# Where the low parts of the first weights are made, and how EPS is added, in the opening of a fused attention and mixture-of-experts kernel

## The diff under test

The low parts of the first five pieces are all made on GpSimd (before, the two gate pieces among them were made on VectorE), with a semaphore of their own for the gate pieces. A tile `eps` holds EPS, set once; two of the additions of EPS read it as a second operand in place of an immediate. The lists change: VectorE takes A0 and B0 earlier and the third pair's M2 later, ScalarE makes piece 0 ahead of K1, GpSimd normalises (Q0, Q1) earlier and has W0 and W2, and TensorE gets 15 identity products in place of 7 behind the five at the start. A tile `pad_128` of 64 bytes per partition stands ahead of `h_act`; the tile `eps` has 40 bytes.

```diff
+        pad = sb("pad_128", [P, 16])
         with ExitStack() as act_in:
...
         zeros = sb("zeros", [G, P])
+        eps = sb("eps", [P, 2 * (QJ + RJ)])
...
-        FIRST_DVE = order("H0 M0 H1 A0 M1 A1 B0 M2 Q0 B1 H2 C0 Q1 A2 B2 H3 C1 M3 Q2 A3 X0 W0 C2 B3 X1 Q3 X2 C3 W2 X3")
-        FIRST_ACT = order("E0 K0 E1 E2 K1 W0 C0 D0 W1 K2 X0 C1 D1 W2 E3 X1 C2 D2 K3 W3 X2 D3 C3 W4 X3 S0")
-        FIRST_POOL = order("M0 M1 M2 Q0 Q1 W1 M3 Q2 Q3 W3 W4")
-        FIRST_PE = order("A0 Z1 A1 B0 Z1 B1 Z3 C0 Z2 A2 D0 B2 C1 X0 A3 D1 C2 X1 B3 D2 U0.0 U3.0 U1.0 X2 C3 D3 U2.0 U2.1 U2.2 U1.1 X3 "
+        FIRST_DVE = order("H0 M0 A0 H1 M1 B0 A1 Q0 B1 H2 M2 C0 Q1 A2 B2 H3 C1 M3 Q2 A3 X0 C2 B3 X1 Q3 X2 C3 X3")
+        FIRST_ACT = order("E0 K0 E1 E2 W0 K1 C0 D0 W1 K2 X0 C1 D1 W2 E3 X1 C2 D2 K3 W3 X2 D3 C3 W4 X3 S0")
+        FIRST_POOL = order("M0 M1 Q0 M2 Q1 W0 M3 W1 Q2 W2 Q3 W3 W4")
+        FIRST_PE = order("A0 Z2 B0 Z3 A1 Z2 B1 Z5 C0 Z3 D0 A2 B2 C1 X0 A3 D1 C2 X1 B3 D2 U0.0 U3.0 U1.0 X2 C3 D3 U2.0 U2.1 U2.2 U1.1 X3 "
...
             def split_piece(n):
                 raw, hi, lo, _ = piece(n)
-                if PIECES[n][0] != "gate":
+                if n < EARLY or PIECES[n][0] != "gate":
+                    done = wg_lo_early if PIECES[n][0] == "gate" else wv_lo_set if PIECES[n][0] == "val" else wo_lo_set
                     pool.wait_ge(piece_hi, n + 1)
-                    pool.tensor_tensor(lo, raw, hi.bitcast(F32), ALU.subtract).then_inc(
-                        wv_lo_set if PIECES[n][0] == "val" else wo_lo_set, 1)
+                    pool.tensor_tensor(lo, raw, hi.bitcast(F32), ALU.subtract).then_inc(done, 1)
...
+            dve.memset(eps[:, :], EPS).then_inc(dve_consts, 1)
...
-                    dve.tensor_scalar(den[:, 0:1], den[:, 0:1], EPS, None, ALU.add).then_inc(kv_step, 1)
+                    dve.tensor_tensor(den[:, 0:1], den[:, 0:1], eps[:, 0:1], ALU.add).then_inc(kv_step, 1)
...
-                    dve.tensor_scalar(stat, stat, EPS, None, ALU.add).then_inc(q_step, 1)
+                    dve.tensor_tensor(stat, stat, eps[:, 0:stat.shape[1]], ALU.add).then_inc(q_step, 1)
```

More of the change, by code:

```diff
@@ L243, in linear_attention_moe_moe @@
         raw_loaded = [sem(f"raw_loaded{i}") for i in range(3 * WP)]
-        piece_hi, wg_lo_set, wv_lo_set, wo_lo_set = sem("piece_hi"), sem("wg_lo_set"), sem("wv_lo_set"), sem("wo_lo_set")
+        piece_hi, wg_lo_early, wg_lo_set, wv_lo_set, wo_lo_set = sem("piece_hi"), sem("wg_lo_early"), sem("wg_lo_set"), sem("wv_lo_set"), sem("wo_lo_set")
         x_summed, x_hi_set, x_lo_set = sem("x_summed"), sem("x_hi_set"), sem("x_lo_set")
@@ L266, in linear_attention_moe_moe @@
         y_set, y_stored = [sem(f"y_set{c}") for c in range(YC)], [sem(f"y_stored{c}") for c in range(YC)]
-        POOL_CONSTS, DVE_CONSTS = 10, 15
+        POOL_CONSTS, DVE_CONSTS = 10, 16
         def order(text):
             return [(word[0],) + tuple(int(n) for n in word[1:].split(".")) for word in text.split()]
-        FIRST_DVE = order("H0 M0 H1 A0 M1 A1 B0 M2 Q0 B1 H2 C0 Q1 A2 B2 H3 C1 M3 Q2 A3 X0 W0 C2 B3 X1 Q3 X2 C3 W2 X3")
-        FIRST_ACT = order("E0 K0 E1 E2 K1 W0 C0 D0 W1 K2 X0 C1 D1 W2 E3 X1 C2 D2 K3 W3 X2 D3 C3 W4 X3 S0")
-        FIRST_POOL = order("M0 M1 M2 Q0 Q1 W1 M3 Q2 Q3 W3 W4")
-        FIRST_PE = order("A0 Z1 A1 B0 Z1 B1 Z3 C0 Z2 A2 D0 B2 C1 X0 A3 D1 C2 X1 B3 D2 U0.0 U3.0 U1.0 X2 C3 D3 U2.0 U2.1 U2.2 U1.1 X3 "
+        FIRST_DVE = order("H0 M0 A0 H1 M1 B0 A1 Q0 B1 H2 M2 C0 Q1 A2 B2 H3 C1 M3 Q2 A3 X0 C2 B3 X1 Q3 X2 C3 X3")
+        FIRST_ACT = order("E0 K0 E1 E2 W0 K1 C0 D0 W1 K2 X0 C1 D1 W2 E3 X1 C2 D2 K3 W3 X2 D3 C3 W4 X3 S0")
+        FIRST_POOL = order("M0 M1 Q0 M2 Q1 W0 M3 W1 Q2 W2 Q3 W3 W4")
+        FIRST_PE = order("A0 Z2 B0 Z3 A1 Z2 B1 Z5 C0 Z3 D0 A2 B2 C1 X0 A3 D1 C2 X1 B3 D2 U0.0 U3.0 U1.0 X2 C3 D3 U2.0 U2.1 U2.2 U1.1 X3 "
                          "U1.2 U0.1 U0.2 U1.3 U0.3 U2.3 U4.0 U4.1 U3.1 U3.2 U3.3 U4.2 U4.3")
@@ L946, in _ @@
             dve.tensor_copy(c_idx[:, :], c_i0[:, :]).then_inc(dve_consts, 1)
-            dve.wait_ge(dve_consts, 14)
+            dve.wait_ge(dve_consts, 15)
             dve.tensor_tensor(c_before[:, :, :], c_idx[:, None, 0:E].to_broadcast([1, E, E]),
@@ L1316, in opening @@
                 kind, f, ps = OPENING[n]
-                hi, lo, lo_set, done = (wg_hi, wg_lo, wg_lo_set, gate_summed) if kind == "gate" else (wv_hi, wv_lo, wv_lo_set, val_summed)
+                hi, lo, lo_set, done = (wg_hi, wg_lo, wg_lo_early, gate_summed) if kind == "gate" else (wv_hi, wv_lo, wv_lo_set, val_summed)
                 m, cols = f // 2, slice(P * (f % 2), P * (f % 2) + P)
@@ L1392, in tile @@
                         if u == 0:
-                            pe.wait_ge(wg_lo_set, f // 2 + 1)
+                            pe.wait_ge(*((wg_lo_set, f // 2 - 1) if f >= 4 else (wg_lo_early, f // 2 + 1)))
                         if n:
```

## The computation

```python
# attention: q, k, v are (4, 8, 576, 64)
q_s = exp(q - max(q, -1));  q_s = q_s / (sum(q_s, -1) + 1e-09)
k_s = exp(k - max(k, 2));   k_s = k_s / (sum(k_s, 2) + 1e-09)
kv = einsum('bhsd,bhse->bhde', k_s, v)
x = einsum('bhsd,bhde->bhse', q_s, kv)          # to rows: 2304 x 512
# gated layer: w_gate, w_val 512 x 1536, w_out 1536 x 512
gate = 1.0 / (1.0 + exp(-(x @ w_gate)))
x = gate * (x @ w_val) @ w_out
# routed layer: the best of 8 experts for each token, at most 576 tokens each
out[i] = gate_w[i] * (maximum(x[i] @ w1[e], 0) @ w2[e])
```

## Baseline

| | |
|---|---|
| median of 3 runs | 744.1 us |
| lowest and highest run | 742.38 and 744.54 us |
| the profiled execution's own time | 743.41 us |
| its span | 741.8 us |
| TensorE (PE) busy in the span | 726.3 us, 98% |
| VectorE (DVE) | 368.3 us, 50% |
| ScalarE (ACT) | 280.5 us, 38% |
| GpSimd (POOL) | 241.4 us, 33% |
| granted TensorE clock, mean | 0.99 |
| TensorE's share of the chain that ended last | 94% |

### One profiled run, no edit

One profiled execution on the slowest core, in us unless ns is written; L12 is line 12 of the kernel. 1 busy time (PEld: TensorE's weight loads), 2 busy tenths in 40 slices (PEclk: granted clock), 3 DMA queues, 4 the chain that ended last, 5 costly groups with the idle time before them and its releaser, 6 DMA issues.

```text
span 741.8 us, 11654 instructions
## 1 busy us (share of the span) xinstructions
PE 726.3 (98%) x4372; PEld 658.4 (89%) x4372; DVE 368.3 (50%) x887; ACT 280.5 (38%) x473; POOL 241.4 (33%) x216
## 2 busy tenths in 40 slices
PE   6999999999999999999999999999999999999996
PEld 5798899999899989999999989999988988988984
DVE  6656534553466545664365338723873533533521
ACT  3757652113344344443311141433324434423432
POOL 3568641222333333242232122252015321411212
PEclk7999999999999999999999999999999999999998
DMA  9991049940111121111100002321106451342231
GB/s 234 282 323 41 17 115 28 270 108 1 44 49 49 49 49 44 48 49 33 43 1 1 1 24 76 114 76 46 44 2 219 147 182 61 125 170 94 69 127 49
DMA packets 51015, 64.97 MB, mean 88 GB/s; under 512 B 12692, under 2 KB 39320, under 8 KB 50840
## 3 DMA queue, kind: packets, MB, share of 16 engines
q1 hardware_dynamic: 46808, 54.87, 28.5%
q0 software_dynamic: 4160, 9.48, 4.1%
HBM read 49.33 MB, written 15.00 MB: 87 GB/s over the span
## 4 chain that ended last, share of the span: by engine, by line
PE 94%; DVE 3%; issue 1%; DMA 1%; ACT 1%; SPq 0%; POOL 0%; DVEq 0%; ACTq 0%; POOLq 0%
PE val_ps L1246 9%; PE val_ps L1248 9%; PE val_ps L1247 9%; PE gate_ps L1246 8%; PE gate_ps L1248 8%; PE gate_ps L1247 8%; PE acc_ps L1353 7%; PE acc_ps L1355 7%; PE acc_ps L1354 7%; PE acc_ps L1475 4%; PE acc_ps L1477 4%; PE acc_ps L1476 4%; PE attn_ps L1282 1%; PE rank_ps L1311 1%; PE misc_ps L1311 1%
## 5 line engine op out<-in xcount | busy, mean ns | idle before, releaser
L669 POOL TENSOR_TENSOR h_lo<-h_act,h_hi 128x384 fp32r<-128x384 f32 x72 | 87.3, 1212 | 258.0 <-ACT h_hi L836 258.0
L1117 DVE TENSOR_TENSOR h_act<-val_ps,h_act 128x384 f32<-128x384 f32 x71 | 39.6, 557 | 168.5 <-PE val_ps L1248 166.3
L836 ACT ACTIVATE h_hi<-h_act 128x384 fp32r<-128x384 f32 x72 | 37.8, 525 | 224.2 <-DVE h_act L1117 224.1
L1050 DVE SCALAR_TENSOR_TENSOR product_buf<-row_buf,wr_all 128x512 bf16<-128x512 f32 x144 | 108.9, 793 | 0.2
L1246 PE MATMUL val_ps<-x_hi,wv_hi 128*128 128x384 f32 x280 | 96.1, 343 | 0.0
L1248 PE MATMUL val_ps<-x_hi,wv_lo 128*128 128x384 f32 x280 | 94.2, 336 | 0.0
L1246 PE MATMUL gate_ps<-x_hi,wg_hi 128*128 128x384 f32 x276 | 94.0, 341 | 0.0
L1247 PE MATMUL val_ps<-x_lo,wv_hi 128*128 128x384 f32 x280 | 94.0, 336 | 0.0
L1248 PE MATMUL gate_ps<-x_hi,wg_lo 128*128 128x384 f32 x276 | 92.7, 336 | 0.0
L1247 PE MATMUL gate_ps<-x_lo,wg_hi 128*128 128x384 f32 x276 | 92.5, 335 | 0.0
L1353 PE MATMUL acc_ps<-wo_hi,h_hi 128*128 128x512 f32 x216 | 88.9, 411 | 0.0
(11 more groups left out here) (262 smaller groups left out, 1496.5 us busy)
## 6 DMA issues: line engine op xcount, KB each, us to landing
w_raw<-in_moe_w SPq DMA_DIRECT2D x36, 512.0 KB, 5.0
moe_rows<-row_buf SPq DMA_DIRECT2D x18, 256.0 KB, 2.3
out_rows<-zeros SPq DMA_DIRECT2D x1, 4608.0 KB, 24.3
v_buf<-in_v SPq DMA_DIRECT2D x28, 144.0 KB, 4.2
k_buf<-in_k SPq DMA_DIRECT2D x13, 288.0 KB, 3.3
wg_raw<-in_moe_w_gate SPq DMA_DIRECT2D x6, 512.0 KB, 11.8
wv_raw<-in_moe_w_val SPq DMA_DIRECT2D x6, 512.0 KB, 12.3
wo_raw<-in_moe_w_out SPq DMA_DIRECT2D x6, 512.0 KB, 12.7
```

Source lines behind the costliest of these rows:

```text
L669: pool.tensor_tensor(h_lo[:, s, :], h_act[:, s, :], h_hi[:, s, :].bitcast(F32), ALU.subtract).then_inc(h_lo_set, 1)
L836: act.activation(h_hi[:, s, :], h_act[:, s, :], ACT.Copy).then_inc(h_hi_set, 1)
L1050: dve.scalar_tensor_tensor(out=product_buf[:, x % 2, :], in0=row_buf[:, g, :], scalar=1.0, in1=wr_all[:, e, :], op0=ALU.mult, op1=ALU.mult ...
L1117: dve.tensor_tensor(h_act[:, s, :], val_bank(u, f)[:, 0:T], h_act[:, s, :], ALU.mult).then_inc(gated, 1)
```

## Measured

The kernel now needs 0.63% more time.

| | before | after |
|---|---|---|
| median | 744.09 us (5 runs) | 747.84 us (5 runs) |
| lowest and highest | 742.36 and 744.54 us | 746.96 and 748.54 us |
| profiled execution, own time | 743.41 us | 747.97 us |
| its span | 741.8 us | 746.4 us |

The ratio of after to before is 1.0063, with a 95% interval from 1.005 to 1.0076. The change makes the kernel slower, by 3.75 us between the medians (747.84 less 744.09) and 4.6 us between the two spans.

The account below looks back on a forecast made before the run. TensorE, almost gapless from its first weight product at 24.23 us, bounds the kernel. VectorE savings of 3.5 us at most, limited by GpSimd and ScalarE, leave a gain of 1.8 to 2.2 us: likeliest 742.0 us, range 739.6 to 744.6.

Parts of the forecast that it names:

- I expect the form that reads EPS from a tile not to be held.: Opening, VectorE: adding EPS to six numbers, 2.01 us beside GpSimd, no longer waits; about 1.8 us off VectorE's chain.
- Only the opening can change.: Whole kernel: TensorE is busy almost without a gap from 24.23 us, so the end moves only by what that start moves.
- The gain at the first weight product: Opening, TensorE: the first weight product starts at 22 to 22.5 us, a gain of 1.8 to 2.2 us.
- VectorE then stops being the last to arrive: Ahead of the first weight product: 3.5 us at most off VectorE, but GpSimd still ends the first value piece near 21.4 us.
- which has room for it there: Opening: GpSimd can take the first gate piece's subtraction, 1.69 us of VectorE, once the high part is made.
- The identity products and the clock: Opening, TensorE: eight more fill about 2.2 us of idle time; if they hold the clock, later products are 1.6 us shorter.
- the first x: Opening, TensorE: work that, with the second pair's products, gets some 1.6 us shorter if the clock holds.
- ScalarE's new order: Opening, ScalarE: high part made ahead of the second pair's exponential, costing the first copies behind it about 0.8 us.
- The way named for a slower end: Opening: half clock stays into 20 to 25 us, 2 to 3 us lost, 746 us; slower by over 0.3% had chance 0.11.
- The pad and the addresses counted as zero: SBUF layout: the pad and the shifted addresses were counted as zero effect on the time.

## Review

### Why the prediction was wrong

The prediction was 742.0 us, in a range from 739.6 to 744.6, and forecast a gain of about 2 us with slower at a chance of 0.11. The kernel took 747.84 us, 0.63% more than before, and outside the range.

**The main cause.** The addition of EPS to `kv_den` is one element in each partition. In the new form it has two tensors in SBUF as operands. Where it met a GpSimd operation that had begun before it, it was not finished before that operation ended. At 57.8 us it meets three GpSimd operations without a gap, is held through all three and takes 6.43 us in place of 0.15. Everything behind it on VectorE waits, TensorE idles for 3.05 us, its clock falls to half, and about 2.8 us more are lost until it is back, an estimate from the lag of the gate's activations (5.8 us) less the idle time. With this one line in its old form, and all else of the change kept, the loss was gone: 742.9 us, against 742.9 us for the kernel before on the same chip. With this one line alone added to the kernel before, the time was 748.01 us, a ratio of 1.0074. With the new form kept and GpSimd made to wait, behind its first operation, until the addition was done, the addition took 1.79 us and the kernel 743.82 us, ratio 1.0009 (interval 0.9997 to 1.0022).

Why this call was passed over at two borders stays open. In the kernel after, four other additions in the new form met a GpSimd operation with another right behind it (at 18.73, 20.99, 78.64 and 93.82 us), and each was done 0.02 us after the end of the one that it met. The hold of over 6 us was seen at one place alone, beside the row that begins with the normalisation of `q_rest`, in the kernel after and in the kernel before with the one line added.

**"I expect the form that reads EPS from a tile not to be held."** This is the step that failed, and it was the center of the prediction. In the trace before, an addition of EPS to six elements was held, 2.01 us beside GpSimd's subtraction, and the prediction took the new form to be the cure, with no row that showed that form beside a busy GpSimd. The runs showed it held: 6.43 us at the worst call. The trace before had a pair that could have warned: the subtraction of gate piece 0 took 1.69 us and that of gate piece 1 2.22 us, with GpSimd at work, while the same operation took 1.23 us at 39.11 us; both are two-tensor operations on VectorE. In the kernel after the addition for q is still held: 0.43 us at 18.73 us and 0.99 us at 23.64 us, which ends with GpSimd's subtraction of gate piece 1 at 24.6 us. And the addition for kv_den, which was never held in its old form (0.153 to 0.155 us, all 16), was held in the new one: its median is 0.85 us and its longest 6.43 us. So the change replaced a form that was held at times with six elements and never with one by a form that is held with both.

The Trainium skill, in "SBUF — State Buffer", section "Who interferes with whom", says this: a VectorE instruction with two SBUF inputs contends with a GpSimd instruction that reads SBUF, one with at most one SBUF input outside the two-port modes does not, and which of two waits is decided by who issues first. The traces agree on the two kinds of addition to one element: two tensors 6.43 us, one tensor with an immediate 0.15 us and with a scalar operand from the same tile 0.21 us. The same page's section "Summary: rules for kernel authors" has the second to issue blocked until the first finishes. The four other additions just named agree with that, at 0.02 us. At 57.77 us it was longer: the addition outlasted the first operation by 4.66 us (64.20 less 59.54) and was done only behind the third. There the measurement decides.

**"Only the opening can change."** This failed with it. The edit stands in a helper that runs for all sixteen pairs, and the loss sits at the fifth pair, in the first tile. Only those calls of the changed lines that lay near 20 us had been costed.

**The gain at the first weight product: "VectorE then stops being the last to arrive", 22 to 22.5 us.** In the profiled execution the start came at 22.68 us, with VectorE no longer last: ahead of it TensorE waited 0.71 us for GpSimd's normalisation of the third pair, which now stands behind a subtraction of 2.37 us. That the number was so near is in part luck: the same lists and the same opening started at 22.72 and 23.68 us in two executions of one kernel, with the old form for `kv_den`. A gain of 1.8 to 2.2 us was mis-sized, since its base of 24.23 us was one execution. The unchanged kernel started at 25.19 us in another, and a kernel with the old lists at 22.81 us. In the timed runs the change without its kv_den line gained nothing that shows (ratio 1.0007, interval 0.9997 to 1.0017).

One price was left out: the prediction moved the subtraction of the first gate piece to GpSimd, "which has room for it there". Beside it VectorE had a step of the maximum of k, also with two inputs in SBUF, and that took 1.97 us in place of 0.55.

```profile
15.36 1.97 DVE L963 TENSOR_TENSOR k_half<-k_buf 96x384 f32<-96x384 f32 x1
```

```profile
14.55 2.36 POOL L683 TENSOR_TENSOR wg_lo<-wg_raw,wg_hi 128x1024 fp32r<-128x1024 f32 x1
```

In the kernels with the old form and with the scalar operand for `kv_den` it took 2.72 and 2.70 us. So the move took 1.69 us off VectorE and put 1.4 to 2.2 us of another wait on it; how much of that reached the first weight product is not shown.

**The identity products and the clock.** Eight more of them were to keep the clock up, and so to shorten the second pair's products and the first x by 1.6 us. Partly right. The clock held at 1.00 from 10 to 15 us, where the trace before had 0.51, then fell all the same and had a mean of 0.67 from 15 to 20 us: TensorE was busy for only 0.58 us between 14 and 16 us, waiting mostly for ScalarE. So the second pair's product with v took 0.87 us in place of 1.51, and the first x, which had been counted too, the same 1.65 us as before. ScalarE's new order was the other half of that: TensorE waited 1.25 us for its copy of the first pair behind gate piece 0 and the second exponential.

**The way named for a slower end** was a half clock that stays into the opening's products. A half clock did take about 2.8 us, but from 65 us on, and behind an idle time that the prediction did not have.

**The pad and the addresses counted as zero.** Nothing speaks against it: with both kept, the kernel was at 1.0007 of before. A kernel without the pad was not tried.

### What to carry to other kernels

Before an instruction on VectorE is given a second SBUF tensor, look at what GpSimd does beside every one of its calls, not only beside the one that is to be mended: a one-element addition cost 6.43 us here, and the same value as a scalar operand of the one-tensor form 0.21 us. Even where the other calls lose a microsecond unnoticed, one call can be held through several GpSimd operations in a row. Here a wait of GpSimd for the addition, behind the first of three operations, cut the hold from 6.43 to 1.79 us. And take a base such as the start of a stage from more than one trace, when the gain that hangs on it is no larger than the spread of that start.

### What was not expected of the hardware

- At one place VectorE's two-tensor addition did not get in between GpSimd operations that follow each other without a gap: it waited through two such borders, 6.43 us in all. Four other additions of that trace got in at the first such border, 0.02 us after it. What makes the difference is not shown.
- An idle time of 3.05 us on TensorE cost almost as much again in clock, about 2.8 us: the clock fell in it and was back only about 6 us after the work had begun again.
- In one and the same kernel the clock in the opening was back at full by 22 us in one execution and still at half at 26 us in another, with nearly a microsecond between the starts of the first weight product (24.23 and 25.19 us).
